# Attention scores on four quarters of the array, a warm-up on zeros, and an earlier first mix

### Which function is being tuned?

```python
# q, k, v: (4 batches, 8 heads, 576 positions, 64)
scores = np.matmul(q, k.transpose(0, 1, 3, 2)) / 8
scores = np.where(block_i >= block_j, scores, -1e9)       # blocks of 64 positions
attn = np.exp(scores - scores.max(-1)); attn /= attn.sum(-1) + 1e-9
x = (attn @ v)                                            # heads side by side: (4, 576, 512)
# first MoE stage
xk, xr = mu * x + (1 - mu) * x_prev                       # x_prev: x one position back
x = sigmoid(xr @ w_r) * (relu(xk @ w_k) ** 2 @ w_v)
# second MoE stage
u = x + (relu(x.T @ w_tok1) @ w_tok2).T
out = u + relu(u @ w_ch1) @ w_ch2
```

### Which lines change?

Queries and keys are stored in both orders of the two heads. They are copied once each, scaled by 1/4 and 1/2, and no longer split; a block's scores are one plain fp32 product for each head, of 64 x 64 weights. Even blocks use the quarters on one diagonal of the array and odd blocks those on the other. The copies are made by GpSimd; the first pair's queries are scaled by VectorE, and its keys are used as they came. 24 products of 64 x 64 on zeros stand ahead of the first scores. The first four of the eight mixes of tile 0 move into the last pair but one, and the last pair's steps are put in another order: its inverse sums come first, the remaining mixes before its own sums. TensorE's loop over the pairs is unrolled.

The core of the diff (layout of SBUF, names of semaphores and the order of the DMA issues are left out):

```diff
@@ -346,20 +353,27 @@
             def scores(it, s, j):
-                if j == 0:
-                    pair = it * 2 + s
-                    if later(it) or s:
-                        pe.wait_ge(key_lo, pair)
-                    else:
-                        pe.wait_ge(first_key_lo, 1)
-                    pe.wait_ge(q_lo, pair + 1)
+                pair = it * 2 + s
+                first = not later(it) and s == 0
+                keys = KR if first else KS
+                if j == 0 and first:
+                    pe.wait_ge(first_key, 16)
+                    pe.wait_ge(first_q, 1)
+                elif j == 0:
+                    pe.wait_ge(key_kept, pair)
+                    pe.wait_ge(q_kept, pair)
+                elif j == 4 and first:
+                    pe.wait_ge(k_in[0], 16)
+                    pe.wait_ge(first_q, 2)
...
                 for c, (lo, hi) in enumerate([(0, w)] if w <= 512 else [(0, w // 2), (w // 2, w)]):
-                    for n, (q, k) in enumerate(((QH, KH), (QH, KL), (QL, KH))):
-                        last = nc.tensor.matmul(PS[:, bank + c, 0:hi - lo], q[:, s, j, :, :].rearrange("p h q -> p (h q)"),
-                                                k[:, s, lo:hi], start=n == 0, stop=n == 2)
+                    swapped = (j + c) % 2
+                    for h in range(2):
+                        rows = slice(DH, P) if h != swapped else slice(0, DH)
+                        last = nc.tensor.matmul(PS[DH * h:DH * h + DH, bank + c, 0:hi - lo], QS[rows, s, j + c, :],
+                                                keys[rows, s, swapped, lo:hi], start=True, stop=True)
                 last.then_inc(s_ready, 1)
@@ -379,13 +393,16 @@
-            def turn_inverses(it, s):
+            def turn_inverses(it, s, more):
...
                 pe.wait_ge(rinv_done, pair + 1)
-                pe.wait_ge(x_front_done, pair * 3 + XF_FREE)
-                nc.tensor.matmul(PS[0:NB, 6, 3 * P:4 * P], RINV[:, s, 0:NB], IDF[:, :], start=True, stop=True).then_inc(rinv_turned, 1)
+                if more:
+                    pe.wait_ge(x_front_done, pair * 3 + XF_FREE)
+                else:
+                    pe.wait_ge(exp_done, 9 * PAIRS + E_FREE)
+                nc.tensor.matmul(PS[0:NB, 6 if more else 3, 3 * P:4 * P], RINV[:, s, 0:NB], IDF[:, :], start=True, stop=True).then_inc(rinv_turned, 1)
@@ -423,23 +441,24 @@
                         scores(*ahead(it, s, 1), j)
-                    if gs[0] == 0 and before:
+                    if gs[0] == (0 if more else 2) and before:
                         weigh_back(*before)
-                    if gs[0] == 2:
-                        turn_inverses(it, s)
+                    if gs[0] == (2 if more else 0):
+                        turn_inverses(it, s, more)
                 weigh_front(it, s)
...
             pe.wait_ge(zeros_done, ZEROS)
+            still = PR[:, POFF[0] + BLOCK:POFF[0] + 2 * BLOCK]
+            for _ in range(WARM):
+                nc.tensor.matmul(PS[0:BLOCK, 7, 0:BLOCK], still, still, start=True, stop=True)
             for j in range(NB):
                 scores(0, 0, j)
-            pe.wait_ge(const_ready, 1)
+            pe.wait_ge(const_in, 16)
             step(0, 0, None, True)
-            with pe.Fori(0, PAIRS // 2 - 1) as it:
-                step(it, 1, (it, 0), True)
-                step(it + 1, 0, (it, 1), True)
-            step(PAIRS // 2 - 1, 1, (PAIRS // 2 - 1, 0), False)
+            for pair in range(1, PAIRS):
+                step(*divmod(pair, 2), divmod(pair - 1, 2), pair < PAIRS - 1)
             weigh_back(PAIRS // 2 - 1, 1)
@@ -231,13 +231,18 @@
                 pair = it * 2 + s
-                sp.dma_start(KR[:, s, :], kT[pair]).then_inc(k_in[s], 16)
-                sp.dma_start(QR[:, s, :, :, :], qT[pair]).then_inc(q_in[s], 16)
+                sp.dma_start(KR[:, s, :, :], kT[pair]).then_inc(k_in[s], 16)
+                sp.dma_start(QR[:, s, :, :], qT[pair]).then_inc(q_in[s], 16)
...
                 pair = it * 2 + s
-                sp.wait_ge(q_lo, pair - 1)
+                if later(it - 1) or s:
+                    sp.wait_ge(q_kept, pair - 2)
+                    sp.wait_ge(key_kept, pair - 2)
+                else:
+                    sp.wait_ge(s_ready, 9)
+                    sp.wait_ge(first_q, 2)
                 keys_queries(it, s)
@@ -660,25 +671,28 @@
             def step(it, s, before, more, casts):
-                nxt, then = ahead(it, s, 1), ahead(it, s, 2)
-                for j in range(NB):
-                    if more:
-                        maximum(*nxt, j)
+                nxt = ahead(it, s, 1)
+                if not more:
+                    inverse_sums(it, s)
+                    keep_inverses(it, s, more)
+                    keep_front(*before)
+                    keep_back(*before)
+                    mix(0, range(4, 8))
+                    keep_front(it, s)
+                    keep_back(it, s)
+                for j in range(NB) if more else ():
+                    maximum(*nxt, j)
                     if j == 3:
...
                             keep_front(*before)
-                    if casts and j in (3, 5):
-                        queries_hi(*then, j // 2 - 1)
                     if j == 5:
-                        keep_inverses(it, s)
+                        keep_inverses(it, s, more)
                     if j == 6 and before:
                         keep_back(*before)
-                    if not more and j in (3, 6):
-                        mix(0, [j // 3 + 1])
-                    if more and not casts and j in (5, 7):
-                        mix(0, [j // 2 - 2])
-                if s == 0:
+                    if not casts and j in (2, 4, 6, 8):
+                        mix(0, [j // 2 - 1])
+                if s == 0 and casts:
                     weights_hi(it)
@@ -688,29 +702,23 @@
                 nc.vector.memset(z.bitcast(F32), 0.0).then_inc(zeros_done, 1)
-            dve.wait_ge(k_in[0], 16)
-            nc.vector.tensor_scalar(KH[:, 0, :], KR[:, 0, :], DH ** -0.5, None, ALU.mult).then_inc(first_key_hi, 1)
-            dve.wait_ge(first_key_hi, 1)
-            nc.vector.scalar_tensor_tensor(out=KL[:, 0, :], in0=KR[:, 0, :], scalar=DH ** -0.5, in1=KH[:, 0, :].bitcast(F32),
-                                           op0=ALU.mult, op1=ALU.subtract).then_inc(first_key_lo, 1)
-            dve.wait_ge(q_hi, 2)
-            nc.vector.tensor_tensor(QL[:, 0, :, :, :], QR[:, 0, :, :, :], QH[:, 0, :, :, :].bitcast(F32),
-                                    ALU.subtract).then_inc(q_lo, 1)
-            dve.wait_ge(const_in, 16)
-            alone(IDR[:, :], IDF[:, :]).then_inc(const_ready, 1)
+            dve.wait_ge(q_in[0], 16)
+            for some in (EARLY, LATE):
+                nc.vector.tensor_scalar(QS[:, 0, some, :], QR[:, 0, some, :], DH ** -0.5, None, ALU.mult).then_inc(first_q, 1)
             for j in range(NB):
                 maximum(0, 0, j)
-                if j in (1, 3):
-                    queries_hi(0, 1, j // 2)
             dve.sem_inc(x_front_done, XF_FREE)
...
             step(0, 0, None, True, True)
+            dve.wait_ge(const_in, 16)
+            alone(IDR[:, :], IDF[:, :]).then_inc(const_ready, 1)
             dve.wait_ge(mu_in, 32)
...
             step(PAIRS // 2 - 2, 1, (PAIRS // 2 - 2, 0), True, True)
+            weights_hi(PAIRS // 2 - 1)
             dve.wait_ge(omu_ready, 1)
@@ -871,24 +877,20 @@
                 last = isinstance(it, int) and it == PAIRS // 2 - 1
-                for js, gs in (((0, 1, 2, 3), (2, 3)), ((4, 5), (4, 5)), ((6, 7), (6, 7)), ((8,), (0, 1))):
+                for n, (js, gs) in enumerate((((0, 1, 2, 3), (2, 3)), ((4, 5), (4, 5)), ((6, 7), (6, 7)), ((8,), (0, 1)))):
                     for j in js if more else ():
                         exponentials(*ahead(it, s, 1), j)
-                        if last and s == 0 and j in (5, 7):
-                            mixed_hi(0, [j // 2 - 2])
                     for g in gs:
...
                             keep_turned(*ahead(it, s, 1), g)
-                    if not more and js[0] in (0, 4):
-                        mixed_hi(0, [2 + js[0] // 4])
+                    if last and s == 0:
+                        mixed_hi(0, [n])
             act.sem_inc(exp_done, E_FREE)
...
             nc.scalar.activation(SUM[:, 0, 9:10], NMAX[:, 9:10], ACT.Exp)
-            act.wait_ge(q_in[0], 16)
-            nc.scalar.copy(QH[:, 0, :, :, :], QR[:, 0, :, :, :]).then_inc(q_hi, 2)
             for j in range(NB):
@@ -965,16 +967,13 @@
                     pool.wait_ge(s_ready, pair * 9 - 9)
-                by = EIGHTH[:, 0:1].to_broadcast([P, S])
-                nc.gpsimd.tensor_tensor(KH[:, s, :], KR[:, s, :], by, ALU.mult).then_inc(key_hi, 1)
-                pool.wait_ge(key_hi, pair)
-                nc.gpsimd.tensor_tensor(KR[:, s, :], KR[:, s, :], by, ALU.mult).then_inc(key_scaled, 1)
-                pool.wait_ge(key_scaled, pair)
```

(70 more changed lines are left out.)

### What does the profiler show before the change?

One profiled execution on the slowest core, in us unless ns is written; L12 is line 12 of the kernel. 1 busy time (PEld: TensorE's weight loads), 2 busy tenths in 40 slices (PEclk: granted clock), 3 DMA queues, 4 the chain that ended last, 5 costly groups with the idle time before them and its releaser, 6 DMA issues.

```text
span 821.2 us, 14114 instructions
## 1 busy us (share of the span) xinstructions
PE 801.2 (98%) x4848; PEld 738.0 (90%) x4848; DVE 363.7 (44%) x688; ACT 269.3 (33%) x661; POOL 268.9 (33%) x199
## 2 busy tenths in 40 slices
PE   5999999997999999999999999999999999999998
PEld 5788888876888888888888988999999999999998
DVE  5777777756454545454556172121303213022210
ACT  5877777773323232323223212210201001020110
POOL 5677777745343434343473940000000000000000
PEclk9999999999999999999999999999999999999999
DMA  6455455421100000000015100000000000000001
GB/s 222 132 158 165 161 163 175 133 91 58 45 2 0 0 0 0 0 0 0 0 34 208 65 1 0 0 1 40 0 0 38 0 38 0 0 38 0 38 0 38
DMA packets 25811, 41.99 MB, mean 51 GB/s; under 512 B 3649, under 2 KB 14657, under 8 KB 25793
## 3 DMA queue, kind: packets, MB, share of 16 engines
q1 hardware_dynamic: 25792, 41.77, 15.4%
HBM read 36.97 MB, written 4.79 MB: 51 GB/s over the span
## 4 chain that ended last, share of the span: by engine, by line
PE 74%; POOL 12%; issue 9%; DVE 3%; DMA 1%; ACT 0%; POOLq 0%; SPq 0%; DVEq 0%; ACTq 0%
PE PS L343 72%; POOL KL L960 2%; POOL QL L960 2%; POOL KR L971 2%; POOL KH L969 2%; POOL WKR_LO L960 2%; DVE XSL L749 1%; PE PS L512 1%; POOL WV_LO L960 1%; PE PS L361 1%; DVE XSH L747 1%; DMA QR<-in_qT 1%; DMA SPREAD<-inverse 0%; DVE RA L657 0%; POOL XL L960 0%
## 5 line engine op out<-in xcount | busy, mean ns | idle before, releaser
L954 ACT ACTIVATE HH<-PS 128x384 fp32r<-128x384 f32 x72 | 35.4, 492 | 239.1 <-PE PS L343 239.1
L343 PE MATMUL PS<-UH,C_HI 128*128 128x384 f32 x288 | 96.2, 334 | 0.0
L343 PE MATMUL PS<-UL,C_HI 128*128 128x384 f32 x288 | 96.2, 334 | 0.0
L343 PE MATMUL PS<-UH,C_LO 128*128 128x384 f32 x288 | 96.2, 334 | 0.0
L343 PE MATMUL PS<-HH,C_LO 128*128 128x384 f32 x288 | 96.2, 334 | 0.0
L343 PE MATMUL PS<-HH,C_HI 128*128 128x384 f32 x288 | 96.2, 334 | 0.0
L343 PE MATMUL PS<-HL,C_HI 128*128 128x384 f32 x288 | 96.2, 334 | 0.0
L799 DVE SCALAR_TENSOR_TENSOR HL<-PS,HH 128x384 fp32r<-128x384 f32 x72 | 40.1, 557 | 119.9 <-ACT HH L954 119.9
L577 DVE TENSOR_REDUCE NMAX<-PS 128x1 f32<-128x64 f32 (+2 forms) x144 | 69.3, 487 | 41.1 <-PE PS L361 38.7
L833 ACT ACTIVATE PR<-PS,NMAX 128x64 f32<-128x64 f32 (+2 forms) x144 | 75.9, 531 | 23.2 <-DVE NMAX L577 19.9
L960 POOL TENSOR_TENSOR K2L<-RB,K2H 128x384 fp32r<-128x384 f32 x48 | 49.6, 1035 | 73.5 <-ACT K2H L909 73.5
(11 more groups left out here) (106 smaller groups left out, 1758.9 us busy)
## 6 DMA issues: line engine op xcount, KB each, us to landing
QR<-in_qT SPq DMA_DIRECT2D x16, 576.0 KB, 5.0
C_RAW<-in_w_c SPq DMA_DIRECT2D x2, 3072.0 KB, 10.8
KR<-in_kT SPq DMA_DIRECT2D x16, 288.0 KB, 3.8
SPREAD<-inverse SPq DMA_DIRECT2D x32, 144.0 KB, 3.0
VB<-in_v SPq DMA_DIRECT2D x16, 256.0 KB, 2.7
out<-XU SPq DMA_DIRECT2D x5, 768.0 KB, 3.3
WKR_RAW<-in_w_kr SPq DMA_DIRECT2D x8, 384.0 KB, 3.5
WV_RAW<-in_w_v SPq DMA_DIRECT2D x8, 256.0 KB, 4.2
```

The costliest lines, as they stand in the source:

```text
L343: last = nc.tensor.matmul(o, a, b, start=start and i == 0, stop=stop and i == n - 1)
L954: nc.scalar.activation(HH[:, f, :], PS[:, f % 3, 0:TILE], ACT.Relu).then_inc(h_hi, 1)
```

### What were the times without the change?

| | us |
|---|---|
| time, median of 3 | 821.72 |
| the profiled execution: its time | 823.19 |
| the profiled execution: span | 821.2 |
| PE busy | 801.2 (98%) |
| DVE busy | 363.7 (44%) |
| ACT busy | 269.3 (33%) |
| POOL busy | 268.9 (33%) |

### What did the forecast say?

TensorE was taken to set the attention stage's pace. From 821.7 us, 16 for 15 pairs and 9 for the edges come off: 796 us, range 786 to 819; faster 0.78, within 0.3% 0.08, slower 0.14.

### Faster or slower?

Change in run time: -2.3%.

The changed kernel took 802.86 us (median of 4 runs, 802.14 to 803.74), the kernel before 822.37 us beside it (820.58 to 823.2): a ratio of 0.977, 95% interval 0.9755 to 0.9786. The profiled execution has a span of 801.0 us, 20.2 less than the 821.2 of before.

The account below looks back on a forecast made before the run.

Parts of the forecast that it names:

- 9 us for the edges: At the kernel's edges: 4 us at the start, about 2.5 us each at the MoE stage's start and the last copies.
- The price of the quarter products: Attention scores on TensorE: a pair's 2,880 columns, nearly four products abreast, would cost 2.9 us.
- The price of the old scores: Attention stage: score products cover 19.10 of TensorE's 40 us, so about 5.2 us of each 10.94 us pair.
- The switches of shape: TensorE, attention stage: seven more switches between array shapes cost about 0.6 us a pair, an estimate.
- The saving on TensorE: Attention stage: cheaper scores less the added switches leave TensorE 1.7 us less work a pair.
- What arrives through ScalarE's chain: Attention stage: ScalarE needs 8.5 us a pair, chained through the maxima; 1.1 us a pair arrives, 16 over 15 pairs.
- The start: Kernel start: TensorE's 9.2 us wait for the first split shrinks to one scaling, with the warm-up's help: 4 us gained.
- the step that put a gain on it: Kernel start: the warm-up lifts the clock ahead of the first scores, counted within the 4 us gain.
- The last pair: Last attention pair: earlier mix and reordering give back about 2.5 us of TensorE's 3.0 us wait for the last copies.
- The start of the MoE stage: MoE start: earlier mix and reordered last pair give back about 2.5 us of TensorE's 3.1 us wait.
- The way to the other side: Attention scores: each product's two records hold up other quarters, only two run abreast, kernel takes 831 us; slower 0.14.

### Why the forecast of 796 us held the direction and the range, and where its terms missed

The main cause of the 19.5 us between the medians is that the score products now run on both pairs of 64 x 64 quarters side by side. With both diagonals the bursts of a pair take 3.29 us; with one diagonal, all else equal, they take 5.45 us and the kernel 831.24 us (one run), 28 us more and 10 more than the kernel before. Over 15 pairs this stage gave 10.4 of the 20.2 us of the spans; the rest came at two edges, 4.9 us each. The forecast had 16 and 9 us there. That its 9 us for the edges stand beside 9.8 measured is luck, as the single edges show.

- **The price of the quarter products.** The forecast took 2.9 us from the rate of the half-array weighting (1.9 ns a column with two abreast, half of it with four). The bursts came to 3.29 us, ways out of the quarter shape included: 1.1 ns a column. Four products ran abreast, as forecast, at a price that was 0.4 us too low.
- **The price of the old scores: the term that was mis-sized most.** The forecast took 5.2 us a pair from TensorE's busy time, in which a product's record overlaps those of its neighbours. From start to start the old bursts take 5.04 us, and about 0.26 of these are a tail of the transposes ahead: in three of four bursts the first product lasts 0.08 to 0.09 us longer than the next of its width, and in the changed kernel that time stands ahead of the quarter products. So some 4.8 us could be saved, not 5.2.
- **The switches of shape.** The forecast allowed 0.6 us a pair for seven, a figure from no row. A one-column quarter product put into the transposes showed 0.09 us on the way in and 0.09 out beyond the same product on the full array, and 64 of them made 10.9 us. Outside the bursts a pair pays 4 x 0.09 us and 0.06 for the transposes that follow scores, 0.43 us in all; other ways out are in the 3.29 us. The term was of the right size. The Trainium skill says in "TensorEngine Tiling (Array Packing)", Key Properties: "Changing tiling mode (not just tile) drains the TensorE". The runs agree that such a change costs time, 0.17 us for the round trip; that it is a drain they do not show.
- **The saving on TensorE.** These terms together: 1.7 us a pair forecast, 5.04 - 3.29 - 0.76 = 0.99 measured, where 0.76 us is what the transposes grew by.
- **What arrives through ScalarE's chain.** The forecast let 1.1 of 1.7 us arrive, as ScalarE is chained to the scores. 0.69 of 0.99 us arrived. The wait is of the kind that was forecast: the transposes behind the front sums start 0.13 to 0.20 us late, when ScalarE's copy ends. Another, ahead of the inverse sums in every second pair, ends with VectorE's scaling. The loss was 0.3 us and not 0.6, in both cases a third.
- **The start.** 4 us forecast, 4.9 measured, but for half of the reason only. Dropping the split let the scaled queries lie ready at 5.4 us where the scores had started at 9.2. The warm-up, forecast to help, held the scores until 7.2 us: 2.05 us of the 4.9 are their earlier start, 2.85 their shorter way to the transposes. Without the warm-up the kernel took 802.53 us, no more than with it, so the step that put a gain on it failed. What each of the dropped split and the cheaper products gave here was not tested by itself.
- **The last pair.** 2.5 us forecast, none measured. The reordered pair did lose its wait of 2.8 us for a copy, but the signal that hands the first PSUM banks to the MoE stage sits in VectorE's program behind all its work on that pair, and TensorE waited 1.8 us for it, besides 0.8 us for the inverse sums that now come first. With that one line moved the stretch took 9.4 instead of 11.2 us and the kernel 800.61 us.
- **The start of the MoE stage.** 2.5 us forecast, 4.9 measured. The wait of 3.1 us went. In the kernel before, VectorE was still mixing the first tile until 198.3 us and made the result that TensorE waited for behind that; in the changed kernel its last mix ends at 176.5 us, 2 us ahead of the same result. What the forecast missed is that a stretch at a lower clock had followed the wait (below), some 1.7 us more. This is read from the two traces; no run changes this seam alone.
- **The way to the other side.** The forecast named the two records of a product holding up the other quarters, so that only two run abreast, at 831 us. The quarters did run side by side: the first records of four products start together at 98.93 us (below). The kernel held to one diagonal shows the price that this would have had, 831.24 us, with 5.45 us for the bursts where 5.4 were named.
- Unrolling TensorE's loop, which no term counted, gave nothing: the kernel before with this alone has a ratio of 1.0006 (0.9993 to 1.0019).
- Of the four first mixes that stand in the last pair but one, two stood there before the change as well; only the other two came from the last pair.

### What carries over to other kernels?

Two small products abreast on half of the array cost more (5.45 us a pair) than the three fp32r products that they replace here (5.04); only the use of all four quarters, with both operands laid out in both orders, made plain fp32 cheaper. Count every change of shape, and look for its price in the work ahead of the small products too. Do not take what a kind of work costs from its busy time: measure from start to start, over the neighbours as well, since a tail can move from one kind to the other. When work is moved off a seam, look at where the seam's first signals stand in each engine's program: one signal behind the moved work ate all that a reordered pair had won.

### What did the runs show of the hardware?

**A lower clock can follow a wait.** The windows of the kernel before around its wait in the MoE stage (busy time of PE, PEld, DVE, ACT, POOL, then the granted clock):

```profile
196.00:199.00 3.00, 0.00 (x0) 0.00 (x0) 2.85 (x5) 1.09 (x3) 1.51 (x2) 1.00 0.00 0
199.00:202.00 3.00, 2.99 (x11) 2.97 (x12) 1.58 (x3) 1.76 (x3) 2.31 (x5) 0.63 0.01 4
202.00:204.00 2.00, 2.00 (x9) 2.00 (x9) 1.31 (x2) 0.48 (x1) 1.76 (x2) 0.70 0.82 250
204.00:206.00 2.00, 2.00 (x13) 2.00 (x13) 1.08 (x3) 0.51 (x1) 1.02 (x1) 1.00 0.85 270
```

TensorE stood still for 3 us, worked on, and then had a mean granted clock of 0.63 and 0.70, so for most of this time the lower level of 1.2 GHz, before it was back at 2.4. A product of 384 columns lasted 0.53 us at that level and 0.34 us before and after. The loss is 3 x 0.37 + 2 x 0.30 = 1.7 us on top of the wait. In the changed kernel's profile the wait of 1.8 us at the same seam left the granted clock at 1.00; over the whole kernel it was 1.000 in three of its four executions and 0.998 in one, and 1.000 in all four of the kernel without that wait. The length of the longest wait does not settle it: the kernel with the quarter products in its transposes fell to 0.66 after waits of 1.1 and 0.5 us. That the wait is the cause is likely, not shown.

**Four quarters abreast.** The timeline of the changed kernel from 98.93 to 98.96 us has one row for TensorE's scores, and it holds the first records of four products, of 448 and 512 columns for each head; the second records start 0.43 us and more later:

```profile
98.93 0.66 PE L375 MATMUL PS<-KS,QS 64*64 64x448 f32 x4
```

**Two row halves into one bank.** The two heads of a block use different row halves of the array and write to the same bank of PSUM, on different partitions. The kernel held to one diagonal shows both at once, here the first and then the second records of a block of 512 columns (timeline of 104.10 to 104.12 us and of 104.45 to 104.50):

```profile
103.84 0.59 PE L375 MATMUL PS<-KS,QS 64*64 64x512 f32 x2
...
104.27 0.59 PE L375 MATMUL PS<-KS,QS 64*64 64x512 f32 x2
```

A record of 512 columns holds its quarter for 0.43 us, 0.84 ns a column. The four records of the two heads would take 1.7 us one after the other; from 103.84 to the next work at 104.80 us it is 0.96. So the heads ran side by side in one bank.

**Open.** Why the first split product behind transposes starts early and lasts long was not isolated, nor were the last 0.07 us a pair: 4.8 - 3.29 - 0.43 gives 1.06 us, and 0.99 were measured.
